# Delta-rule attention and two expert layers in one core: half of the solves' 64x64 tiles moved to the other half of the partitions

**Profile.** How to read it: one execution, slowest core, us unless ns; L and a number is a source line. 1 busy time by engine, 2 the same in 40 slices (tenths; PEclk the granted TensorE clock), 3 DMA queues, 4 the chain that set the end, 5 groups by cost and what they waited for, 6 DMA issues and landing times.

```text
span 940.2 us, 27203 instructions
## 1 busy us (share of the span) xinstructions
PE 892.5 (95%) x10970; PEld 760.8 (81%) x10971; DVE 466.4 (50%) x964; ACT 412.3 (44%) x745; POOL 194.2 (21%) x146
## 2 busy tenths in 40 slices
PE   4578999999999999999999999988999999999998
PEld 4577777887878887878888887877989999898987
DVE  8999578645874577457722243252223323232221
ACT  4135754654465437553633465612233333323332
POOL 3000000000000000000000033617667451576311
PEclk9689999999999999999999999989999999999999
DMA  8009856653754465545553777318567452452100
GB/s 330 3 7 335 319 194 231 251 182 131 236 194 180 138 227 209 180 137 178 169 180 111 229 276 276 127 47 289 198 246 295 174 199 77 179 225 82 60 24 6
DMA packets 33153, 167.66 MB, mean 178 GB/s; under 512 B 4862, under 2 KB 8100, under 8 KB 27170
## 3 DMA queue, kind: packets, MB, share of 16 engines
q1 hardware_dynamic: 26402, 136.47, 41.1%
q0 software_dynamic: 6560, 29.70, 8.8%
q10 hardware_dynamic: 96, 0.10, 0.0%
HBM read 143.04 MB, written 23.40 MB: 177 GB/s over the span
## 4 chain that ended last, share of the span: by engine, by line
PE 85%; DVE 7%; issue 3%; DMA 2%; ACT 2%; POOL 1%; ACTq 0%; DVEq 0%; POOLq 0%
PE ACC L1281 7%; PE HP L1268 7%; PE HP L1270 6%; PE ACC L1283 6%; PE ACC L1282 6%; PE HP L1269 6%; PE HP L1655 5%; PE ACC L1687 4%; PE ACC L1686 4%; PE ACC L1688 4%; PE HP L1656 4%; PE HP L1657 4%; PE P L1145 3%; PE P L1666 3%; PE AUX L1294 1%
## 5 line engine op out<-in xcount | busy, mean ns | idle before, releaser
L397 POOL TENSOR_TENSOR we_l<-raw_e,we_h 128x768 fp32r<-128x768 f32 x16 | 29.7, 1874 | 572.7 <-ACT we_h L535 572.7
L501 ACT ACTIVATE relu<-HP 128x512 f32<-128x512 f32 x96 | 57.5, 599 | 204.8 <-PE HP L1270 204.7
L815 DVE TENSOR_TENSOR h_l<-h,h_h 128x512 fp32r<-128x512 f32 x96 | 66.3, 690 | 143.0 <-ACT h_h L509 142.9
L1281 PE MATMUL ACC<-h_h,ring 128*128 128x512 f32 x288 | 117.0, 406 | 2.8 <-DVE h_l L815 2.8
L1268 PE MATMUL HP<-x_h,ring 128*128 128x512 f32 x288 | 117.8, 409 | 1.6 <-DVE x_l L808 1.6
L1270 PE MATMUL HP<-x_l,ring 128*128 128x512 f32 x288 | 112.7, 391 | 0.0
L1282 PE MATMUL ACC<-h_h,ring 128*128 128x512 f32 x288 | 112.6, 391 | 0.0
L1283 PE MATMUL ACC<-h_l,ring 128*128 128x512 f32 x288 | 112.5, 391 | 0.0
L1269 PE MATMUL HP<-x_h,ring 128*128 128x512 f32 x288 | 112.5, 391 | 0.0
L1497 POOL TENSOR_TENSOR we_l<-raw_e,we_h 128x1536 fp32r<-128x1536 f32 (+2 forms) x24 | 84.0, 3519 | 19.8 <-DMA we_h<-in_w 19.4
L1599 DVE TENSOR_TENSOR hT_l<-P,hT_h 128x512 fp32r<-128x512 f32 x60 | 38.6, 686 | 92.4 <-ACT hT_h L1548 92.4
(11 more groups left out here) (228 smaller groups left out, 1685.4 us busy)
## 6 DMA issues: line engine op xcount, KB each, us to landing
ring<-w_scratch SPq DMA_DIRECT2D x80, 768.0 KB, 4.4
raw_e<-in_w SPq DMA_DIRECT2D x16, 1536.0 KB, 7.0
w_scratch<-ring SPq DMA_DIRECT2D x16, 768.0 KB, 4.5
we_h<-in_w POOLq DMA_DIRECT2D x6, 1536.0 KB, 9.4
kT<-in_kT SPq DMA_DIRECT2D x6, 1024.0 KB, 8.0
kk<-in_k SPq DMA_DIRECT2D x6, 1024.0 KB, 7.2
qT<-in_qT SPq DMA_DIRECT2D x6, 1024.0 KB, 7.7
we_h<-in_w POOLq DMA_DIRECT2D x6, 1024.0 KB, 6.3
```

The costliest lines, as they stand in the source:

```text
L1281: pe.matmul(ACC[m][:, :], wout_h[:, cols], h_h[n % 2][:, :], start=f == 0, stop=False)
```

**Old kernel.**

| what | value |
| --- | --- |
| median of 3 executions | 943.87 us (942.41 to 945.64) |
| profiled execution | 941.93 us, span 940.2 us, mean granted clock 0.984 |
| TensorE busy | 892.5 us (95%) |
| VectorE, ScalarE, GpSimd busy | 466.4 (50%), 412.3 (44%), 194.2 us (21%) |
| share of TensorE in the chain that ended last | 85%; VectorE 7%, ScalarE 2%, DMA 2% |
| all solves (L1145), 768 records | 26.6 us busy, over 12 chunks |
| same number of scores or keys on state (L1110, L1125), 704 records | 13.6 and 12.6 us busy |
| one load of the weight ring (768 KB) | 4.4 us from issue to landing |
| slot 26 (277.6 us) to slot 0 of the next pair (293.6 us) | six slots in 16.0 us |

**Reference program.**

```python
def _attn_ref(q, k, v, beta):            # (4, 8, 768, 48): 32 heads of 48 columns
    k_n = k / (np.linalg.norm(k, axis=-1, keepdims=True) + 1e-06)
    state = np.zeros((B, H, D, D)); y = np.zeros_like(q)
    for t in range(S):
        kt, vt, bt = k_n[:, :, t], v[:, :, t], beta[:, :, t, None]
        y[:, :, t] = np.einsum('bhd,bhde->bhe', q[:, :, t], state)
        v_old = np.einsum('bhde,bhd->bhe', state, kt)
        state = state + bt[:, :, :, None] * np.einsum('bhd,bhe->bhde', kt, vt - v_old)
    return y

def _moe_ref(x, w_in, w_out):            # 3072 tokens, 384 -> 2048 -> 384
    h = np.maximum(x @ w_in, 0.0)
    return h * h @ w_out

def _moe2_ref(x, w_gate, w1, w2):        # 8 experts, each 384 -> 1024 -> 384
    logits = x @ w_gate
    expert_idx = np.argmax(logits, axis=1)
    probs = softmax(logits); gate_w = probs[arange(N), expert_idx]
    for e in range(E):
        mask = expert_idx == e
        out[mask] = gate_w[mask, None] * (np.maximum(x[mask] @ w1[e], 0.0) @ w2[e])
    return out

def reference(...):
    x = _attn_ref(q, k, v, beta)  # (B, H, S, D) -> rows of B*S tokens, H*D = 384 columns
    return _moe2_ref(_moe_ref(x, ...), ...)
```

**Change tried.** From t = 3 on (`CROSS`), the head pairs with `p // 4 % 2 == 1` have `U`, the result of the solve, in the other half of the partitions than `R`. The solve orders its products so that pairs of the two kinds take turns, and all four tiles occur; its one signal comes at the end of both banks instead of one after each. What is multiplied with `U` must lie there too: the scores `MT` and the second copy of the keys `kk` (prepared so by the host). The state and the outputs stay where they were; the products of the scores and of the state update are written to another bank and column, and the copies out of PSUM have four dimensions. As the sums of squares are taken from `kk`, those of the moved pairs come out in the wrong half; ScalarE issues two small DMAs (`cross_sums`, slot 26) that bring them back, before the roots, which move from slot 28 to 29, and the norms from 29 to 30. The number of matmuls, their shapes and the number of elements copied are the same.

```diff
@@ -39,6 +39,7 @@
 LAG = 12
+CROSS = 3
 GROUPS = ((8, 10), (10, 18), (18, 26), (26, NSLOT))
@@ -222,6 +224,25 @@
     def block_cols(n):
         return slice(BLK * (n % 2), BLK * (n % 2 + 1))
+
+    def crossing(t, p):
+
+        return p // 4 % 2 if t >= CROSS else 0
+
+    def by_crossing(sums):
+        return sums.rearrange("p (c x q) -> p c x q", x=2, q=4)
+
+    def home(t, p):
+
+        g, i = p // 8, p % 8
+        return (g ^ i // 4, 4 * g + i % 4) if t >= CROSS else (g, i)
+
+    def homed(tile, x):
+
+        return tile.rearrange("p (n q) d -> p n q d", q=4)[:, slice(1, 3) if x else slice(0, 4, 3)]
+
+    def by_four(bank, width):
+        return bank[:, 0:8 * width].rearrange("p (n q d) -> p n q d", n=2, q=4)
 
     def pairs(g):
@@ -420,8 +441,16 @@
         def roots(t):
             act.wait_ge(ss_done, t + 1)
+            after(act, ss_in, 32 * (t - CROSS + 1))
             after(act, ng_done, t)
             act.activation(root, ss, ACT.Sqrt).then_inc(root_done, 1)
+
+        def cross_sums(t):
+
+            act.wait_ge(ss_done, t + 1)
+            for half in range(2):
+                act.dma_start(by_crossing(ss)[half_of(half), :, 1, :],
+                              ss_far[half_of(1 - half), :].rearrange("p (c q) -> p c q", q=4)).then_inc(ss_in, 16)
 
         def diagonal_blocks(t, par):
@@ -471,7 +500,11 @@
         def copy_U(c, g):
...
             after(act, y_done, c)
-            act.activation(U[:, pairs(g), 0:D], per_pair(P[g], D), ACT.Copy).then_inc(u_done, 1)
+            if c < 2 * CROSS:
+                act.activation(U[:, pairs(g), 0:D], per_pair(P[g], D), ACT.Copy).then_inc(u_done, 1)
+            else:
+                act.activation(U[:, :, 0:D].rearrange("p (g x q) d -> p x g q d", x=2, q=4)[:, g], by_four(P[g], D),
+                               ACT.Copy).then_inc(u_done, 1)
 
         def copy_y(t, par, x, banks=P):
@@ -565,7 +598,9 @@
                 copy_N(t + 1, (0, 1))
-            elif s == 28 and t + 2 < NCH:
+            elif s == 26 and t + 2 < NCH:
+                cross_sums(t + 2)
+            elif s == 29 and t + 2 < NCH:
                 roots(t + 2)
...
         def opening(n):
@@ -650,7 +685,14 @@
         def sum_squares(t):
...
             after(dve, root_done, t)
-            dve.tensor_reduce(ss, sq[:, :, :], AX.X, ALU.add).then_inc(ss_done, 1)
+            if t < CROSS:
+                dve.tensor_reduce(ss, sq[:, :, :], AX.X, ALU.add).then_inc(ss_done, 1)
+            else:
+                after(dve, ss_in, 32 * (t - CROSS))
+                sides = sq[:, :, :].rearrange("p (c x q) d -> p c x q d", x=2, q=4)
+                dve.tensor_reduce(by_crossing(ss)[:, :, 0, :], sides[:, :, 0], AX.X, ALU.add)
+                dve.tensor_reduce(ss_far.rearrange("p (c q) -> p c q", q=4), sides[:, :, 1], AX.X,
+                                  ALU.add).then_inc(ss_done, 1)
 
         def norms(t):
@@ -793,14 +835,22 @@
             after(dve, s_new, 2 * (c - 1) + g + 1)
-            dve.tensor_tensor(St[(c + 1) % 2][:, pairs(g), 0:D], St[c % 2][:, pairs(g), 0:D], per_pair(P[g], D),
-                              ALU.add).then_inc(s_new, 1)
+            new, old = (St[n % 2][:, :, 0:D] for n in (c + 1, c))
+            if c < 2 * CROSS:
+                dve.tensor_tensor(new[:, pairs(g), :], old[:, pairs(g), :], per_pair(P[g], D), ALU.add).then_inc(s_new, 1)
+            else:
+                dve.tensor_tensor(homed(new, g), homed(old, g), by_four(P[g], D), ALU.add).then_inc(s_new, 1)
 
         def mask_scores(c, g, banks=P):
...
             after(dve, y_done, c)
-            dve.tensor_tensor(MT[:, pairs(g), :], per_pair(banks[g], HC), triu[c % 2][:, :].unsqueeze(1).broadcast_to([128, 8, HC]),
-                              ALU.mult).then_inc(mt_done, 1)
+            mask = triu[c % 2][:, :].unsqueeze(1)
+            if c < 2 * CROSS:
+                dve.tensor_tensor(MT[:, pairs(g), :], per_pair(banks[g], HC), mask.broadcast_to([128, 8, HC]),
+                                  ALU.mult).then_inc(mt_done, 1)
+            else:
+                dve.tensor_tensor(homed(MT[:, :, :], g), by_four(banks[g], HC),
+                                  mask.unsqueeze(1).broadcast_to([128, 2, 4, HC]), ALU.mult).then_inc(mt_done, 1)
 
         def rows_lo(t):
@@ -964,7 +1014,7 @@
                 scale_values(t + 1)
-            elif s == 29 and t + 2 < NCH:
+            elif s == 30 and t + 2 < NCH:
                 norms(t + 2)
@@ -1107,7 +1157,8 @@
                         r, p = rows_of(half), 8 * g + i
-                        last = pe.matmul(banks[g][half_of(half ^ g), HC * i:HC * (i + 1)], kT[t % 2][r, p, cols],
+                        x, col = home(t, p)
+                        last = pe.matmul(banks[x][half_of(half ^ x), HC * col:HC * (col + 1)], kT[t % 2][r, p, cols],
                                          qT[r, p, cols], start=True, stop=True)
@@ -1139,12 +1190,17 @@
             for g in range(2):
-                for i in range(8):
+                for i in (0, 4, 1, 5, 2, 6, 3, 7):
                     for half in range(2):
                         r, p = half_of(half ^ g), 8 * g + i
-                        last = pe.matmul(P[g][r, D * i:D * (i + 1)], TT[r, NP * par + p, :], R[r, p, :],
-                                         start=True, stop=True)
-                last.then_inc(sv_done, 1)
+                        far = crossing(t, p)
+                        bank, col = (far, 4 * g + i % 4) if t >= CROSS else (g, i)
+                        last = pe.matmul(P[bank][half_of(half ^ g ^ far), D * col:D * (col + 1)], TT[r, NP * par + p, :],
+                                         R[r, p, :], start=True, stop=True)
+                if t < CROSS:
+                    last.then_inc(sv_done, 1)
+            if t >= CROSS:
+                last.then_inc(sv_done, 2)
 
         def update_state(t, par):
@@ -1157,8 +1213,10 @@
                     for half in range(2):
-                        r, p = half_of(half ^ g), 8 * g + i
-                        last = pe.matmul(P[g][half_of(half), D * i:D * (i + 1)], kk[t % 2][r, par, p, :], U[r, p, 0:D],
+                        p = 8 * g + i
+                        x, col = home(t, p)
+                        r = half_of(half ^ x)
+                        last = pe.matmul(P[x][half_of(half), D * col:D * (col + 1)], kk[t % 2][r, par, p, :], U[r, p, 0:D],
                                          start=True, stop=True)
@@ -1177,16 +1235,17 @@
             pe.wait_ge(mt_done, 2 * c + 2)
-            for g in range(2):
-                if g == 1:
+            for near in range(2):
+                if near == 1:
                     pe.wait_ge(from_state, c + 1)
-                for b, q in product(range(2), (0, 2, 1, 3)):
+                for n, q in product(range(2), (0, 2, 1, 3)):
+                    g, b = (near ^ n, n) if t >= CROSS else (near, n)
                     x, cols = q // 2, slice(HC * (4 * g + 2 * b + q % 2), HC * (4 * g + 2 * b + q % 2 + 1))
                     for half in range(2):
-                        r, p = half_of(half ^ g), 8 * g + 4 * b + q
+                        r, p = half_of(half ^ near), 8 * g + 4 * b + q
                         last = pe.matmul(banks[x][half_of(half ^ x), cols], U[r, p, :], MT[r, p, :], start=c == 0,
-                                         stop=c == 0 or g == b == q % 2 == 1)
-                last.then_inc(y_done if g == 1 else from_state, 1)
+                                         stop=c == 0 or near == n == q % 2 == 1)
+                last.then_inc(y_done if near == 1 else from_state, 1)
 
         def outputs(t, par):
@@ -1759,10 +1818,13 @@
 
-    def by_position(a, width):
+    def by_position(a, width, cross=NCH):
 
...
         out[..., :D] = exchanged(a.reshape(NP, 2, NCH, 2, HC, D)).transpose(2, 1, 4, 3, 0, 5)
+        for p in range(NP):
+            if p // 4 % 2:
+                out[cross:, :, :, :, p] = out[cross:, ::-1, :, :, p].copy()
         return out
@@ -1776,7 +1838,7 @@
         "kT": transposed(k), "qT": transposed(q),
-        "k": by_position(k, HC).reshape(NCH, 128, 2, NP, HC), "v": by_position(v, D).reshape(NCH, 128, 2 * NP, D),
+        "k": by_position(k, HC, CROSS).reshape(NCH, 128, 2, NP, HC), "v": by_position(v, D).reshape(NCH, 128, 2 * NP, D),
         "beta": np.ascontiguousarray(exchanged(beta.reshape(NP, 2, NCH, 2, HC)).transpose(1, 4, 2, 3, 0).reshape(128, NCH, 2 * NP)),
...
         "w_gate": np.ascontiguousarray(inputs["moe2_w_gate"].reshape(KD, 128, NE).transpose(1, 0, 2)),

```

More of the change, by code:

```diff
@@ L68, in delta_tiles @@
             stril=[sb(f"stril{p}", [128, HC]) for p in range(2)], triu=[sb(f"triu{p}", [128, HC]) for p in range(2)],
-            small=sb("small", [128, 10, 2 * NP]))
+            small=sb("small", [128, 11, 2 * NP]))
 def dense_tiles(nc):
@@ L151, in front @@
     ss, root, guard, rn, rn2, ng = (small[:, n, :] for n in range(6))
+    ss_far = small[:, 10, 0:NP]
```

(2 more changed lines are left out.)

**Forecast.** The prediction took TensorE as the bound where the change acts, busy 76.80 and 76.91 us of 77. Solves save 12.6 - 7.0 = 5.6 us, less 0.4 for small waits: about 5.2 under 943.87, so 938.7 us, range 936.9 to 941.5.

**Effect.** New time over old: 0.9926, so faster.

The changed kernel took 936.17 us, the median of 6 executions (935.89 to 938.79), against 943.14 us (941.5 to 948.29) for the kernel before in as many: a ratio of 0.9926, 95% interval 0.9898 to 0.9954. The two profiled executions, 941.93 and 936.01 us, are 5.9 us apart, with spans of 940.2 and 934.3 us and the same mean granted clock of 0.984.

A forecast was written before the change was run, and what follows sets the result against it.

The forecast's parts named there:

- A solve should take about 1.15 us.: Solves of t = 3 to 5: with four tiles in turn, each takes about 1.15 us instead of 2.07.
- Nearly all of it is on the path.: Six solves of t = 3 to 5: nearly all of the 5.6 us saved on TensorE shortens the path.
- The copies of U do not move.: ScalarE after a solve: copies still start 1.79 us after its start, behind the dense layer's block; the shorter solve is over.
- The 0.4 us allowed for small waits: Deduction from the solves' saving: 0.4 us allowed for small waits, leaving about 5.2 us.
- The prediction's strongest rival: ScalarE at the roots: tiny DMAs queue, next relu 2 to 3 us late in three pairs, about 947 us; slower: chance 0.04.
- about 5.2 us less than 943.87: Whole kernel: the solves' 5.6 us less 0.4 us for small waits, taken from 943.87 us.
- the forecast of 938.7: Whole kernel's time: 938.7 us, range 936.9 to 941.5; chance 0.80 of being faster by over 0.3%.
- 5.6: Six solves of t = 3 to 5: 12.6 us should fall to 7.0, a saving of 5.6 us.
- The prediction's range of 4.6 us: Whole kernel's time: between 936.9 and 941.5 us.

The follow-up runs named there:

- the second timing: The changed kernel with no edit, timed once more in more rounds against the kernel before: 936.85 us against 942.22, ratio 0.9931.
- the timing with 31 executions: Timing of the changed kernel with each bank's products in plain order 0 to 7, against the kernel before: 943.23 us against 943.66, ratio 0.9993.

**Why the prediction was right in kind and too small.**

**The main cause.** The gain comes from the six solves of t = 3 to 5: with their products spread over four 64x64 tiles instead of two, each takes 1.15 us instead of 2.07 (the last one 1.39, and the fourth has a gap inside it in either kernel), together 12.6 - 7.3 = 5.3 us of busy time on an engine that is busy 76.8 us of 77 there. Three runs isolate it. With only the solve changed in the kernel before, and none of the rearrangement around it, the kernel took 937.6 us against 943.66, and the solves 7.3 us. With the two PSUM banks taking turns but every product in its own half, so two tiles, the solves took 12.6 us as before and the kernel 942.76. With ten solves changed instead of six, the solves took 9.0 us less and the kernel 8.1 (934.14 against 942.22). Nor is it the new order of the products by itself: the changed kernel uses it in all its solves, and those of t = 1, whose products stay in their own half, took 2.07 us each as before.

**"A solve should take about 1.15 us."** Right to the hundredth for four of the six. It had been read off steps with as many products of about the same size and a record equally long (220 ns), which already used four tiles. The Trainium skill (TensorEngine Tiling (Array Packing), Tile-to-Partition Mapping and Key Properties) says that a 64x64 tile is tied to a half of the input partitions and a half of the output partitions, and that different tiles load and multiply in parallel. These traces agree: with four tiles 20 to 23 records are running in a step of 0.1 us, with two tiles 10 to 12.

**"Nearly all of it is on the path."** Right. Between the first changed solve and the second, the lead over the trace of before grew by 0.93 us, what one solve gives back, and of the 6.02 us at the scores behind the last one 5.9 are left at the end of the span, 420 us later.

**"The copies of U do not move."** Right, in the solve that was looked at (the second of t = 3): they start 1.79 us after its start before and after, since ScalarE is at the dense layer's block until then; now the solve is over 0.64 us before they start. The rearranged copies cost nothing either (478 and 686 ns for one, against 480 and 685), and TensorE waited for none of this. The 0.4 us allowed for small waits were not needed.

**The feared delay at the roots.** The prediction's strongest rival was that the small DMAs queue behind the large loads and ScalarE stands waiting for them at the square roots. It did not come: the six DMAs land in 2.3 to 3.0 us, the first two are issued by 279.8 us and the roots stand at 286.97, and no wait of ScalarE for them shows. Issuing these two takes 0.60 and 1.62 us, and ScalarE's next copy starts 1.15 us late behind it, a cost that the prediction did not name; TensorE has no gap of 0.3 us or more there.

**The step that failed: "about 5.2 us less than 943.87".** The saving was read in a trace whose execution took 941.93 us, and then subtracted from the median of three executions, 943.87. The difference of 1.9 us belongs to no work that the change touches. It is most of the 2.5 us between the forecast of 938.7 and the measured 936.17. Another 0.7 us is the saving itself: the two profiled executions are 5.9 us apart and not 5.2, since the solves gave 5.3 instead of 5.6, the allowance of 0.4 was not needed, and 0.6 came from gaps that the sum did not have. The changed kernel's median, 0.2 us above its profiled execution, takes the rest back. With its own 5.2 us taken from 941.93, the prediction would have said 936.7. The measured 7.0 us are put together in the same way: 5.9 us between the traces, and 1.2 us by which the median of the kernel before stood above its profiled execution (943.14 against 941.93), less the 0.2.

So part of the 7.0 us is where the executions of the kernel before happened to stand. Those whose mean clock was 0.984, the highest on record, can be compared directly. In the first timing the changed kernel's four took 935.89 to 936.31 us, against 941.93 for the profiled execution of the kernel before: 5.6 to 6.0 us. In the second timing the medians were 936.84 (three) and 941.48 (two): 4.6 us. With the solve alone they were 936.28 (three) and 941.47 (six): 5.2 us. That is the size of the solves' 5.3. Which of 7.0 and 5.4 us (936.85 against 942.22 in the second timing) is nearer to what the change is worth on average, the timings do not settle.

The spread itself goes with the granted clock only in part. In the second timing of the kernel before, seven executions with a mean clock of 0.980 to 0.984 took 940.75 to 943.68 us, and four with 0.975 to 0.977 took 944.78 to 947.68. In the timing with 31 executions the two overlap: one with 0.976 took 941.66 us and one with 0.982 took 946.23. The prediction's range of 4.6 us did not allow for either kernel's median moving by as much as these do.

**What the prediction had not seen, and is small.** The profiled end moved 0.6 us further than the solves account for. 0.35 of it is a wait of TensorE for `R` in t = 2, which is gone in all three traces of kernels with the whole rearrangement from t = 3 on (the changed kernel twice, and once with the products in plain order) and there in the five others. A gap of VectorE of 0.31 us just before it writes `R`, which no row explains, comes and goes with it. The remaining 0.3 us are gaps of the kind that the profile calls issue, which change from run to run: the one at about 269 us, in the preparation of t = 3, was 0.87 us before, 0.56 in the changed kernel's first trace and 0.85 in its second.

**What stays open.** Whether a kernel's layout or order changes how often it meets the low clock. A mean of 0.977 or less was seen in none of 12 executions of the changed kernel and in one of 14 with the changed solve alone (six or ten solves), in 9 of 42 of the kernel before, and in 8 of 10 with the products in plain order. The dips from 60 to 80 us lie where all these kernels issue the same work, which speaks for chance; 8 of 10 speaks against it. And what causes the gap in the fourth solve of t = 3 to 5. It comes after the seventh record in all eight traces: 0.84 us before, with another of 0.96 us some 46 us ahead of it, and 1.11 to 1.91 us in the seven others. Two of these (1.11 and 1.79 us) have the old two-tile products in that solve, so the new tiles are not needed for a longer gap. The profile names no releaser for it.

**What to carry to other kernels.**

When small matmuls of 64x64 tiles always read and write the same half, try a layout in which every second group writes the other half, and look at the time of a whole step, not at the mean of one record: that did not change here (219 and 221 ns) while the step went from 2.07 to 1.15 us. Alternate the tiles from product to product; changing them after eight gave only part (1.51 us). Subtract a saving read in a trace from the time of that same execution, and put the spread between executions into the range.

**What the runs showed of the hardware.**

At the highest mean clock on record, 0.984, the executions of one kernel in one timing lie within 0.3 to 2.4 us of each other (six of the kernel before from 939.89 to 942.24 us). At 0.982 the kernel before took 942.29 to 946.23 us in the same timing, so the mean clock does not fix the time. Nor is the clock steady: from 60 to 70 us, in a stretch where small matmuls and waits alternate, the granted clock was 1.00 in the traces of before and after, and 0.69 to 0.73 in three others whose instructions are the same there, which put them 2.1 to 2.4 us behind. The engine had been at 1.2 GHz (0.50) from 40 to 50 us in all eight traces. The changed kernel itself, profiled twice, was granted 1.00 and 0.66 from 610 to 620 and 620 to 630 us in one trace, 0.66 and 0.83 in the other. From the scores behind the last solve to the end of the span six traces take 424.4 to 425.3 us and two take 427.3 and 427.6.

Further on, the clock fell after the longest gaps only, and not after all: to 0.80 and 0.81 behind gaps of 1.79 and 1.90 us, to 0.72 behind one of 1.91, not at all behind another of 1.91 us or behind those of 1.71, 1.64, 1.11 and 0.84 us. Each dip cost about 1.7 us by the clock rows. The Trainium skill (TensorE: Matmul & The Clock Gate, What's actually happening) says that the same kernel shows a different number of matmuls at the lower clock from one run to the next. The two traces of the changed kernel agree. In this kernel, a gap that grows from 0.84 to 1.9 us can cost twice: its own length and, in some executions, a stretch at a lower clock behind it.

Products in plain order are not held to the two-tile time: with the tiles changing after eight products a solve took 1.51 us, not 2.07. That 16 to 20 records are running in a step of 0.1 us through most of such a solve suggests that TensorE starts on the other two tiles while the first two still have work; this is an inference, no row shows it. The Trainium skill (TensorE: Matmul & The Clock Gate, The mechanism) says that weight loads for another row group are pulled ahead of matmuls in flight. That rule alone does not tell the kernels apart: consecutive products change the row half in the kernel before too, and what is new is that both column halves occur for each row half. No run here shows the mechanism.
